# The products with w_in as two row tiles of 64 rows, one per batch, that change over half way through a tile of columns

## The chip, the cores and the metric

One Trainium2 chip, one of its cores. The metric is device time in microseconds (us), median over runs. Engines: PE is TensorE's matmul part, PEld its weight loads, DVE VectorE, ACT ScalarE, POOL GpSimd, SP the engine that issues most DMAs. PE's clock in the records has two levels, 1.2 and 2.4 GHz; a granted share of 1.00 is the upper one.

## What is computed

Attention with a soft cap on the scores, then two MLPs without biases, all in float32. Cut to what matters:

```python
# q, k, v: (2, 12, 448, 64); x: (896, 768); w_in: (768, 2048); w_out: (2048, 768), two pairs of them
scores = cap * np.tanh((q @ k.T) / sqrt(64) / cap)
x = softmax(scores) @ v                  # heads side by side: 896 tokens x 768
h = x @ w_in1;  x = np.maximum(h, 0)**2 @ w_out1
h = x @ w_in2;  x = h / (1 + np.exp(-h)) @ w_out2
```

The change is in `h = x @ w_in` of both layers.

## The kernel before, in words

**Attention** takes the first 97 us of the span. It works on pairs of heads: a head has 64 features, so the two heads of a pair lie in partitions 0 to 63 and 64 to 127, and the score products (L470) are made as two row tiles of 64 rows, one per head, in plain float32. The products with v (L477), with the last rows (L467, L489) and the sums (L498) are made as column tiles or 64x64 tiles. The result x lies transposed in SBUF: 12 blocks of 128 features x 448 tokens, `x_hi[:, b * KC + kk, :]` with b the batch (2) and kk the block of features (KC = 6).

**Float32 products as three passes.** In the MLPs each operand is split into a high part rounded to float32r and the low rest (`x_hi`, `x_lo`, weights `hi`, `lo`). A product of a 128x128 weight block and a 128x448 block of x is three matmuls into one PSUM bank: hi*hi (L557), hi*lo (L558), lo*hi (L559), each with a weight load of its own. They stand in the helper `passes`.

**The MLP, tiles and order.** A layer is done in two stages (s = 0, 1), each of 8 tiles of 128 columns of w_in (p = 0 to 7, functions `hidden_first` and `hidden`), and then of three groups g of seven products with sums of blocks of w_out (function `model`, 21 products of 4 blocks of 3 matmuls). One tile of columns is 2 batches x 6 blocks x 3 passes = 36 matmuls of 448 columns, into two PSUM banks, one per batch: `ring[2 * (p % 2) + b]`. So even and odd tiles use different pairs of banks. `hidden_first` makes the tiles p = 0 and 1 of layer 0, stage 0, part of them between the last heads of attention. `hidden` makes the other 30 tiles; in one of them (layer 1, stage 0, p = 0, called `fresh`) it also waits for each block of x as it is made.

**What else a tile involves.** SP loads the 384 KB of w_in of a tile (L357), ACT rounds them to `hi` (L716), DVE makes `lo` (L982), which lets PE start the tile (`s_w_lo`, L576). When the tile's last matmul is done (`s_tile`, L594), ACT copies both banks to SBUF (L749, ReLU or SiLU), DVE squares them in layer 0 (L1021), DVE makes sums of neighbours (L1034 to L1049) and ACT and DVE split them into `g_hi`, `g_lo` (L768, L1028) for the products with w_out. `s_h`, which ACT counts up with its copies, frees the banks for the tile after next (L578).

Each engine's order is written out by hand; each waits on semaphores with constant values. On PE, a wait that is not yet met holds everything behind it.

Of the kernel before, what the change touches and what calls it, by code (L numbers as in the profile page):

```python
# [17 lines left out]
def attention_then_two_mlps(nc, q, k, v, cap, w_in1, w_out1, w_in2, w_out2, out):  # L18
# [3 lines left out]
    B, H, S, D = q.shape  # L22
# [5 lines left out]
    PAIRS = B * H // 2  # L28
    KC = DM // P
# [33 lines left out]
    with ctx:  # L63
        def sem(name):
            return ctx.enter_context(nc.semaphore(name))

        def sb(stack, name, shape, dt=F32, side=None):
            return stack.enter_context(nc.sbuf_tensor(name, shape, dt, side=side))
# [50 lines left out]
        with ExitStack() as act_x:  # L119
            sb(act_x, "x_step", [P, BL // 2], side="right")  # L120
            x_hi = sb(act_x, "x_hi", [P, B * KC, S], F32R, side="right")
            x_lo = sb(act_x, "x_lo", [P, B * KC, S], F32R, side="right")
# [6 lines left out]
        ring = [banks[:, i, :] for i in range(4)]  # L129
# [28 lines left out]
        s_x = sem("s_x")  # L158
# [3 lines left out]
        s_w_hi = sem("s_w_hi")  # L162
        s_w_lo = sem("s_w_lo")
        s_tile = sem("s_tile")
        s_prod = sem("s_prod")
        s_h = [sem(f"s_h{i}") for i in range(2)]
        s_square = sem("s_square")
# [64 lines left out]
        def tile_no(layer, s, p):  # L232
            return FC * layer + SF * s + p
# [4 lines left out]
        def item(layer, s, p):  # L238

            return ITEMS * (STAGES * layer + s) + p  # L240
# [4 lines left out]
        def post(layer, s, g, n):  # L245

            return 14 * GROUPS * layer + (5 * g if s == 0 else 5 * GROUPS + 9 * g) + n

        def y_copies(layer, g, n):

            return 2 * (GROUPS * layer + g) + n
# [17 lines left out]
        def tile_split(p):  # L269
            at = (p % 2) * 2 * KC * P  # L270
            return [w_hl[:, at + i * KC * P:at + (i + 1) * KC * P].rearrange("p (k m) -> p k m", m=P)
                    for i in range(2)]
# [183 lines left out]
        def _(pe):  # L456
# [97 lines left out]
            def passes(dst, w, kk, mov_hi, mov_lo, start, stop, onto=False):  # L554

                hi, lo = w
                pe.matmul(dst, hi[:, kk, :], mov_hi, start=start, stop=False, skip_group_check=onto)  # L557
                pe.matmul(dst, hi[:, kk, :], mov_lo, start=False, stop=False, skip_group_check=onto)  # L558
                return pe.matmul(dst, lo[:, kk, :], mov_hi, start=False, stop=stop, skip_group_check=onto)  # L559
# [15 lines left out]
            def hidden(layer, s, p):  # L575
                pe.wait_ge(s_w_lo, item(layer, s, p) + 1)  # L576
                if p >= 2:
                    pe.wait_ge(s_h[layer], B * (SF * s + p - 1))  # L578
                else:
                    before = (layer, s - 1) if s else (layer - 1, STAGES - 1)  # L580
                    pe.wait_ge(s_post, post(*before, 2, 0))
                    if s == 1:
                        pe.wait_ge(s_y_act, y_copies(layer, 2, 0))
                fresh = layer == 1 and s == 0 and p == 0

                order = [(kk, b) for kk in (0, 3, 1, 4, 2) for b in range(B)] + [(5, 1), (5, 0)]
                for n, (kk, b) in enumerate(order):
                    if fresh:
                        ready = 4 * (n // 4) + (2, 3, 1, 4)[n % 4] if n >= 8 else 4 * (n // 4 + 1)
                        pe.wait_ge(s_x, PAIRS + ready)  # L590
                    last = passes(ring[2 * (p % 2) + b][:, 0:S], tile_split(p), kk,
                                  x_hi[:, b * KC + kk, :], x_lo[:, b * KC + kk, :],
                                  n < B, n >= B * KC - B)
                last.then_inc(s_tile, 1)  # L594

            def model(layer, s, g, n):
# [48 lines left out]
            for layer in range(2):  # L645
                for s in range(STAGES):
                    for p in range(2 if layer + s == 0 else 0, SF):
                        hidden(layer, s, p)
                    for g in range(GROUPS):
                        for n in range(NP):  # L650
                            model(layer, s, g, n)
# [664 lines left out]
```

## Time and profile before

| what | value |
|---|---|
| time, median of 2 runs | 533.47 us (533.16 and 533.79) |
| span of the profiled execution, first to last instruction | 530.5 us |
| the runs' times less that span | 2.7 to 3.3 us |
| PE busy | 521.6 us (98%), 2628 matmuls |
| weight loads busy | 440.2 us (83%) |
| DVE, ACT, POOL busy | 363.4, 261.1, 77.5 us |
| granted TensorE clock, mean | 0.999 |

The times listed are those of the two runs; the profiled execution has no other time of its own here than one of this kind, so what lies around its span is some 3 us. Busy time of an engine is that in which at least one of its instructions runs. Matmuls overlap in the records: a new one starts before the one before it is through, so their rate is read from start to start, and their duration also holds the time that the last column takes to come out.

### The profile page before, as it was taken

The page shows a single profiled execution, that of the slowest core. Times are in us where ns is not written, and L with a number is a line of the kernel's source. Part 1 is how long each engine was busy: PE and PEld are TensorE (multiplying, and loading weights), DVE is VectorE, ACT ScalarE, POOL GpSimd, SP SyncE. Part 2 cuts the span into 40 slices and gives each one's busy share as a digit, 9 for nine tenths or more (in the row PEclk, how much of TensorE's full clock was granted, in tenths as well). Part 3 has the DMA queues.
Part 4 walks back from the last instruction along what each step waited for, and adds up shares of the span by engine and source line. Part 5 has one row for each costly group of instructions (what it writes and reads, how often), then busy time and mean ns, then how long its engine had stood idle before and what let it go on. Part 6 is the DMA issues. An engine that isn't in the chain of part 4 may idle for free.

```text
span 530.5 us, 7104 instructions
## 1 busy us (share of the span) xinstructions
PE 521.6 (98%) x2628; PEld 440.2 (83%) x2628; DVE 363.4 (69%) x627; ACT 261.1 (49%) x404; POOL 77.5 (15%) x52
## 2 busy tenths in 40 slices
PE   7999999999999999999999999999999999999996
PEld 5333334799999999999999999999999999999996
DVE  3388888797778644677789845556865345568986
ACT  4999997155444322444445344454533144454330
POOL 1999999000000000000000000000000000000000
PEclk9999999999999999999999999999999999999999
DMA  8799611152202202422021025202121241020546
GB/s 221 193 241 226 179 44 32 29 140 59 80 0 80 59 2 59 140 59 65 15 80 39 22 61 139 61 14 67 41 65 34 61 138 34 27 80 2 122 69 97
DMA packets 82181, 42.17 MB, mean 79 GB/s; under 512 B 26848, under 2 KB 79072, under 8 KB 82144
## 3 DMA queue, kind: packets, MB, share of 16 engines
q1 hardware_dynamic: 77984, 40.32, 29.7%
q10 hardware_dynamic: 4128, 1.38, 1.1%
q8 instruction: 21, 0.34, 0.3%
q14 instruction: 16, 0.13, 0.1%
q0 software_dynamic: 32, 0.00, 0.0%
HBM read 38.93 MB, written 2.75 MB: 79 GB/s over the span
## 4 chain that ended last, share of the span: by engine, by line
PE 95%; ACT 3%; issue 1%; DVE 1%; POOL 0%; ACTq 0%; POOLq 0%
PE banks L557 27%; PE banks L558 27%; PE banks L559 27%; PE banks L477 4%; PE banks L470 4%; PE banks L498 2%; PE banks L467 1%; ACT prob L690 1%; ACT prob L683 1%; PE banks L524 1%; PE banks L489 1%; DVE asum L924 0%; ACT prob L680 0%; DVE den_s L916 0%; POOL cap_b L421 0%
## 5 line engine op out<-in xcount | busy, mean ns | idle before, releaser
L557 PE MATMUL banks<-x_hi,w_hl 128*128 128x448 f32 x384 | 139.5, 363 | 0.0
L558 PE MATMUL banks<-x_lo,w_hl 128*128 128x448 f32 x384 | 138.8, 362 | 0.0
L559 PE MATMUL banks<-x_hi,w_hl 128*128 128x448 f32 x384 | 138.7, 361 | 0.0
L557 PE MATMUL banks<-g_hi,w_hl 128*128 128x448 f32 (+1 forms) x340 | 122.8, 361 | 0.0
L559 PE MATMUL banks<-g_hi,w_hl 128*128 128x448 f32 (+1 forms) x340 | 122.3, 360 | 0.0
L558 PE MATMUL banks<-g_lo,w_hl 128*128 128x448 f32 (+1 forms) x340 | 122.1, 359 | 0.0
L557 PEld LDWEIGHTS banks<-x_hi,w_hl 128*128 128x128 f32 x384 | 72.1, 188 | 6.1 <-issue 1.4
L559 PEld LDWEIGHTS banks<-x_hi,w_hl 128*128 128x128 f32 x384 | 71.9, 187 | 5.3
L558 PEld LDWEIGHTS banks<-x_lo,w_hl 128*128 128x128 f32 x384 | 71.9, 187 | 4.4
L982 DVE TENSOR_TENSOR w_hl<-w_raw,w_hl 128x768 fp32r<-128x768 f32 x32 | 31.9, 997 | 55.4 <-ACT w_hl L716 55.3
L559 PEld LDWEIGHTS banks<-g_hi,w_hl 128*128 128x128 f32 x340 | 63.8, 188 | 4.6
L557 PEld LDWEIGHTS banks<-g_hi,w_hl 128*128 128x128 f32 x340 | 63.8, 188 | 4.3 <-DVE w_hl L987 0.4
L749 ACT ACTIVATE work<-banks 128x448 f32<-128x448 f32 x64 | 31.3, 541 | 73.3 <-PE banks L559 64.3
L558 PEld LDWEIGHTS banks<-g_lo,w_hl 128*128 128x128 f32 x340 | 63.7, 187 | 4.1
L729 ACT ACTIVATE w_hl<-w_raw 128x512 fp32r<-128x512 f32 x60 | 37.4, 627 | 42.2 <-PE banks L559 40.5
L768 ACT ACTIVATE g_hi<-work 128x448 fp32r<-128x448 f32 x80 | 43.1, 572 | 27.5 <-DVE work L1049 21.6
L987 DVE TENSOR_TENSOR w_hl<-w_raw,w_hl 128x512 fp32r<-128x512 f32 x60 | 40.9, 687 | 18.7 <-ACT w_hl L729 17.7
L1028 DVE TENSOR_TENSOR g_lo<-work,g_hi 128x448 fp32r<-128x448 f32 x80 | 48.3, 620 | 6.5 <-ACT g_hi L768 5.2
L768 ACT ACTIVATE g_hi<-t_sum 128x448 fp32r<-128x448 f32 x32 | 18.5, 579 | 48.0 <-DVE t_sum L1040 24.5
L690 ACT ACTIVATE prob<-prob,cap_a 128x1792 f32<-128x1792 f32 (+1 forms) x24 | 38.5, 1603 | 0.8
L1021 DVE TENSOR_TENSOR work<-work 128x448 f32<-128x448 f32 x32 | 18.6, 622 | 27.3 <-ACT work L749 27.3
L683 ACT ACTIVATE prob<-banks,qk_scale 128x896 f32<-128x896 f32 x36 | 34.6, 994 | 2.7 <-PE banks L470 2.7
(68 smaller groups left out, 526.4 us busy)
## 6 DMA issues: line engine op xcount, KB each, us to landing
w_raw<-in_moe_w_in_dram SPq DMA_DIRECT2D x32, 384.0 KB, 3.4
w_raw<-in_moe_w_out_dram SPq DMA_DIRECT2D x24, 512.0 KB, 5.3
qk_raw<-in_k_dram SPq DMA_DIRECT2D x44, 112.0 KB, 3.3
qk_raw<-in_q_dram SPq DMA_DIRECT2D x44, 112.0 KB, 3.3
v_t<-in_v_dram SPq DMA_DIRECT2D x24, 96.0 KB, 3.3
out_dram<-rows SPq DMA_DIRECT2D x38, 56.0 KB, 2.2
qk_raw<-in_k_dram ACTq DMA_DIRECT2D x4, 112.0 KB, 3.2
qk_raw<-in_q_dram ACTq DMA_DIRECT2D x4, 112.0 KB, 4.2
```

The source lines that it names most:

```text
L470: last = pe.matmul(banks[:, score_bank(j, u) + h, 0:S], qk_f[j.par][rp, u * P:u * P + P], qk_f[j.par][rp, S:2 * S], start=True, stop=True)
L557: pe.matmul(dst, hi[:, kk, :], mov_hi, start=start, stop=False, skip_group_check=onto)
L558: pe.matmul(dst, hi[:, kk, :], mov_lo, start=False, stop=False, skip_group_check=onto)
L559: return pe.matmul(dst, lo[:, kk, :], mov_hi, start=False, stop=stop, skip_group_check=onto)
L683: act.activation(chunk_of(j, u), banks[:, score_bank(j, u):score_bank(j, u) + 2, 0:S], ACT.Tanh, scale=qk_scale[:, 0:1]).then_inc(s_ring, 1)
L690: act.activation(t, t, ACT.Exp, scale=cap_a[:, 0:1]).then_inc(s_exp, 1)
L729: act.activation(prod_split(g, n)[0], prod_source(g, n), ACT.Copy).then_inc(s_w_hi, 1)
L749: act.activation(work[2 * (p % 2) + b][:, :], ring[2 * (p % 2) + b][:, 0:S], ACT.Relu if layer == 0 else ACT.Silu).then_inc(s_h[layer], 1)
L768: act.activation(g_hi[:, q, i, :], g_source(q)[:, :], ACT.Copy).then_inc(s_g_hi, 1)
L982: dve.tensor_tensor(lo, tile_raw(p), hi.bitcast(F32), ALU.subtract).then_inc(s_w_lo, 1)
L987: dve.tensor_tensor(lo, prod_source(g, n), hi.bitcast(F32), ALU.subtract).then_inc(s_w_lo, 1)
L1028: dve.tensor_tensor(g_lo[:, q, i, :], g_source(q)[:, :], g_hi[:, q, i, :].bitcast(F32), ALU.subtract).then_inc(s_g, 1)
```

## The change

All calls of `hidden` but the `fresh` one go to a new function `hidden_halves`. It makes the same products with contraction over 64 rows in place of 128, as two row tiles (rows 0 to 63 and 64 to 127, `top` = 0 and 1). In the first turn rows 0 to 63 belong to batch 0 and rows 64 to 127 to batch 1; in the second turn it is the other way round. Between the turns PE waits, by the new semaphore `s_half`, until its own last matmuls of the first turn into both banks are done. A tile then has 72 matmuls in 36 pairs. The order of blocks within a tile becomes 0 to 5.

```diff
+        s_half = sem("s_half")
...
                 fresh = layer == 1 and s == 0 and p == 0
+                if not fresh:
+                    hidden_halves(layer, s, p)
+                    return
 
                 order = [(kk, b) for kk in (0, 3, 1, 4, 2) for b in range(B)] + [(5, 1), (5, 0)]
                 for n, (kk, b) in enumerate(order):
-                    if fresh:
-                        ready = 4 * (n // 4) + (2, 3, 1, 4)[n % 4] if n >= 8 else 4 * (n // 4 + 1)
-                        pe.wait_ge(s_x, PAIRS + ready)
+                    ready = 4 * (n // 4) + (2, 3, 1, 4)[n % 4] if n >= 8 else 4 * (n // 4 + 1)
+                    pe.wait_ge(s_x, PAIRS + ready)
...
+            def hidden_halves(layer, s, p):
+
+                hi, lo = tile_split(p)
+                first_halves = tile_no(layer, s, p) - 2 - (1 if layer == 1 else 0)
+                for turn in range(2):
+                    if turn == 1:
+                        pe.wait_ge(s_half, 2 * (first_halves + 1))
+                    for kk in range(KC):
+                        for n, (w, x) in enumerate(((hi, x_hi), (hi, x_lo), (lo, x_hi))):
+                            for top in ((0, 1), (1, 0))[turn]:
+                                b = turn ^ top
+                                rp = slice(D * top, D * top + D)
+                                last = pe.matmul(ring[2 * (p % 2) + b][:, 0:S], w[rp, kk, :],
+                                                 x[rp, b * KC + kk, :],
+                                                 start=turn == 0 and kk == 0 and n == 0,
+                                                 stop=turn == 1 and kk == KC - 1 and n == 2)
+                                if turn == 0 and kk == KC - 1 and n == 2:
+                                    last.then_inc(s_half, 1)
                 last.then_inc(s_tile, 1)
```

## Rows read from the trace of the kernel before

**Rows 1.** The page: busy time by engine, and the chain that ended last.

```profile
PE 521.6 (98%) x2628; PEld 440.2 (83%) x2628; DVE 363.4 (69%) x627; ACT 261.1 (49%) x404; POOL 77.5 (15%) x52
...
PE 95%; ACT 3%; issue 1%; DVE 1%; POOL 0%; ACTq 0%; POOLq 0%
```

**Rows 2.** Busy time by stretch: seven tiles, then 21 products; columns as its second line.

```profile
core 0: us, PE busy (x) PEld busy (x) DVE busy (x) ACT busy (x) POOL busy (x), PEclk, DMA share, GB/s
208.70:258.70 50.00, 50.00 (x252) 46.86 (x251) 36.83 (x60) 23.82 (x44) 0.00 (x0) 1.00 0.27 74
259.10:309.40 50.30, 50.30 (x252) 46.81 (x251) 43.23 (x75) 22.90 (x41) 0.00 (x0) 1.00 0.13 37
```

**Rows 3.** All that PE waited for: us in total, times, longest us.

```profile
PE banks L524 <- POOL warm_t L422: 2.2, 1, 2.2
PE banks L467 <- ACT prob L683: 1.0, 2, 0.6
PE banks L498 <- DVE asum L924: 0.6, 1, 0.6
PE banks L477 <- ACT prob L690: 0.5, 2, 0.2
PE banks L470 <- DVE qk_f L886: 0.3, 1, 0.3
```

**Rows 4.** Timeline inside a tile: start us, us, engine, line, operation, tiles, shape.

```profile
150.26 0.36 PE L559 MATMUL banks<-x_hi,w_hl 128*128 128x448 f32 x1
150.26 0.19 PEld L557 LDWEIGHTS banks<-x_hi,w_hl 128*128 128x128 f32 x1
150.46 0.36 PE L557 MATMUL banks<-x_hi,w_hl 128*128 128x448 f32 x1
150.46 0.19 PEld L558 LDWEIGHTS banks<-x_lo,w_hl 128*128 128x128 f32 x1
150.66 0.36 PE L558 MATMUL banks<-x_lo,w_hl 128*128 128x448 f32 x1
```

**Rows 5.** Timeline near the end: the products of 256 columns.

```profile
523.29 0.28 PE L557 MATMUL banks<-g_hi,w_hl 128*128 128x256 f32 x1
...
524.00 0.28 PE L557 MATMUL banks<-g_hi,w_hl 128*128 128x256 f32 x1
```

**Rows 6.** Timelines of PE and of its loads, a score product in two row tiles.

```profile
60.25 0.65 PE L470 MATMUL banks<-qk_f 64*128 64x448 f32 x2
61.11 0.54 PE L470 MATMUL banks<-qk_f 64*128 64x448 f32 x2
...
60.25 0.30 PEld L470 LDWEIGHTS banks<-qk_f 64*128 64x128 f32 x4 [0.70 <-issue]
60.73 0.19 PEld L470 LDWEIGHTS banks<-qk_f 64*128 64x128 f32 x2 [0.18 <-issue]
61.11 0.19 PEld L470 LDWEIGHTS banks<-qk_f 64*128 64x128 f32 x2 [0.18 <-issue]
61.48 0.19 PEld L470 LDWEIGHTS banks<-qk_f 64*128 64x128 f32 x2 [0.18 <-issue]
```

**Rows 7.** Timelines of PE and its loads where the array's tiling changes.

```profile
91.05 0.36 PE L559 MATMUL banks<-x_hi,w_hl 128*128 128x448 f32 x1
91.34 0.60 PE L498 MATMUL banks<-asum,ones 128*64 128x448 f32 x2
...
96.94 0.48 PE L557 MATMUL banks<-x_hi,w_hl 128*128 128x448 f32 x1
97.26 0.36 PE L558 MATMUL banks<-x_lo,w_hl 128*128 128x448 f32 x1
```

**Rows 8.** Timelines of DVE, PE and its loads where PE had to wait for DVE.

```profile
164.64 0.68 DVE L987 TENSOR_TENSOR w_hl<-w_raw,w_hl 128x512 fp32r<-128x512 f32 x1
...
165.37 0.19 PEld L557 LDWEIGHTS banks<-g_hi,w_hl 128*128 128x128 f32 x1
165.48 0.19 PEld L558 LDWEIGHTS banks<-g_lo,w_hl 128*128 128x128 f32 x1
165.68 0.36 PE L558 MATMUL banks<-g_lo,w_hl 128*128 128x448 f32 x1
```

**Rows 9.** Timeline of the loads: the first score products, after PE's queue was empty.

```profile
7.40 0.33 PEld L470 LDWEIGHTS banks<-qk_f 64*128 64x128 f32 x4 [0.21 <-issue]
```

More of the change, by code:

```diff
@@ L593, in hidden @@
                                   n < B, n >= B * KC - B)
+                last.then_inc(s_tile, 1)
+            def hidden_halves(layer, s, p):
[15 more added lines that the diff above has]
+                                    last.then_inc(s_half, 1)
                 last.then_inc(s_tile, 1)
```

## The prediction

> **What bounds the kernel now.** I read the page first: PE is busy for 98% of the span and 95% of the chain that ended last is PE [rows 1]. Then the list of PE's waits: 4.6 us in all, every one before 97 us, in attention [rows 3]. In the MLPs nothing makes PE wait for more than a fraction of a matmul. Then the busy time by stretch: seven tiles of columns take 50.0 us, 252 matmuls, with the clock at 1.00 and DVE at 74%, ACT at 48% [rows 2]. So from about 97 us on the time is the number of matmuls times their distance from start to start, and what is to be read is that distance.
>
> It is 0.20 us: 50.0 us / 250 steps, and 150.26, 150.46, 150.66 in the timeline [rows 2, 4]. 448 columns at 2.4 GHz, one a cycle, are 186.7 ns, so each matmul costs 13 ns above its stream. The load of the next weights begins as the matmul begins (150.26 and 150.26), and takes 0.19 us; it lies wholly beside the matmul [rows 4]. With 256 columns the distance is (524.00 - 523.29) / 6 = 0.118 us against a stream of 0.107 [rows 5]: the surplus is 11 ns there, so nearly the same for a short matmul as for a long one, though in the short one the load's 0.19 us would not even fit. The length of the load does not set the distance.
>
> **What the change removes, adds and moves.** 32 tiles, less the two of `hidden_first` and the `fresh` one: 29 tiles change, 29 x 36 = 1044 matmuls become 1044 pairs. If the two of a pair run beside each other, each pair takes the place of one matmul, and the columns streamed per tile stay the same. Nothing can be won from the streams; only the surplus of 13 ns could go.
>
> (1) The distance of pairs. Row tiles are in this trace already: score products, plain float32, [rows 6]. Two matmuls start within 0.01 us of each other (0.54 us covers both), two loads likewise, and a pair follows a pair after (61.48 - 60.73) / 2 = 0.375 us. There every matmul streams its 448 columns at two cycles each, 373.3 ns, so the surplus per pair is 2 ns. This shows that two row tiles run side by side with weights of their own. It does not show them with float32r at one column a cycle, and from it come the two ends: a pair every 0.189 us (186.7 + 2, the surplus of [rows 6]) or every 0.200 us (the 13 ns of [rows 4], which each row tile pays for itself, both at once). For other ends: 0.207, if the later of the two adds its delay. I take 0.200: the surplus belongs to this data format and rate, as far as the rows tell. It is nearly the same at 256 columns [rows 5], as if each matmul paid it once. Term: 0 us, bounds -11.5 (1044 x 11 ns) and +7.3 (1044 x 7 ns).
>
> (2) The wait half way. The first turn's last matmuls end 0.36 us after they start [rows 4]; that is when s_half can be complete. A PE that waited for DVE took 165.37 - (164.64 + 0.68) = 0.05 us from the end of DVE's instruction to the load [rows 8]. After a load into an empty array the first matmul is 0.48 long instead of 0.36 [rows 7]: its stream begins 0.12 later. Sum 0.36 + 0.05 + 0.12 = 0.53 us from the start of the last pair to the stream of the next; without the wait it is 0.20 [rows 4]. Cost 0.33 us. Nothing covers it: the wait stands on PE, which works in order, and behind it are queued the second turn's 36 matmuls, then the next tile. 29 x 0.33 = 9.6 us. Bounds: below, if only the array must run empty, as at a change of tiling (0.20, next term), 5.8 us; above, 0.45 each with a slower start, 13 us.
>
> (3) After such a wait PE's queue is empty, and the instructions come one by one. At the first scores, where that was so too, four loads of one pair's two passes span 0.33 us, against 0.30 where they had been queued [rows 9, 6]: the second row tile starts 0.03 us late. The second tile carries that lag to the end of the tile's second turn, and the next tile's first turn is waited for by its later half. 29 x 0.03 = 0.9 us; bounds 0 and 2.9 (0.1 us, the 0.11 between two loads of [rows 8]).
>
> (4) Changes of tiling. Whole array to row tiles and back, 8 in all (layer 0, stage 0: before p = 2 and before the products with w_out; stage 1: two; layer 1, stage 0: after the fresh tile and after p = 7; stage 1: two). In [rows 7] the last whole-array matmul starts at 91.05, the next of another tiling at 91.34, 0.09 past the usual 0.20, and the load must come before the stream: for 128 columns of weights 0.12 more, the 0.48 against 0.36. So 0.21 each, 8 x 0.21 = 1.7 us; bounds 0.7 and 2.5.
>
> (5) Other engines. A tile takes 7.55 instead of 7.2 us. ACT's and DVE's work per tile is unchanged, with 26% idle on DVE [rows 2], and PE waits for neither [rows 3], so longer tiles give them more room. The DMAs of w_in keep their order. The other order of blocks costs nothing, since x is there. PE issues four instructions per pair instead of two; between two loads that come from an empty queue lie 0.11 us with one matmul and a wait between them [rows 8], and the pair's four stay within its 0.20 by the same rate or faster. Cost 0; what is lost if the issue does not keep up is under the rivals.
>
> Sum: 0 + 9.6 + 0.9 + 1.7 = 12.2 us. Against the span: 530.5 + 12.2 = 542.7; the runs' median lies 533.5 - 530.5 = 3.0 above it, so 545.7 us, +2.3%. A measurement of this kernel tells about 2%, 10.7 us, from no change; the sum is just beyond it.
>
> The Trainium skill has a rule for the wait: TensorEngine Tiling, Gotcha 1: PSUM Pressure, says that different row tiles cannot access the same PSUM bank at the same time and that the program has to see to it. No row here shows what happens otherwise; the two batches' banks and the wait half way follow it.
>
> **The rivals.**
>
> Rival A, not slower: the surplus goes. Two row tiles cover for each other while one takes over its new weights, and a pair comes every 0.189 us. For it: tiled matmuls have a surplus of 2 ns [rows 6]. Against it: those stream at half the rate per matmul, which alone could hide 13 ns. Price -11.5 us, which meets the 12.2 of the other terms: span 531.2, time 534.2, within 2%. It decides from a distance of about 0.197 us on, since at 0.1975 the whole is 543 and under +2%. To be faster than before by 2% the waits half way would have to be free as well; the rows leave that nearly no room.
>
> The Trainium skill speaks for Rival A: TensorE: Matmul & The Clock Gate, Part 3, The mechanism, says that a weight load overlaps matmuls in flight only when its row group differs. By that rule the whole-array loads would stand open before each matmul and pairs would hide them. The trace disagrees for loads into the whole array: they begin as the matmul begins and the distance stays at 0.20 [rows 4]; so the rule leaves no more than the 13 ns to be won, Rival A's price.
>
> Rival B: two row tiles do not both run at one column a cycle. In [rows 6] a pair delivers two columns in two cycles, so that rate, one column a cycle over both, is the most that this trace shows. If moving data, the output or a mode of float32r allows no more, a pair takes 2 x 0.20 us. Price 1044 x 0.20 = 209 us: 755 us. Against it: nothing in the scores' rows hints at a shared limit.
>
> Rival C: the loads of a pair, or the issue of its four instructions, take turns. A load's successor can start after 0.11 us [rows 8], two are 0.22 per pair, 22 ns more than 0.20: 1044 x 0.022 = 23 us, 569 us. Against it: in [rows 6] the loads of both tiles run at the same time.
>
> Rival D: the later tile's start adds to each pair, 0.207: +7.3 us, 553 us.
>
> **How the numbers follow.** Forecast 0.55 (pairs at 0.198 to 0.203; 542 to 550), Rival A with all distances under 0.197: 0.20, D 0.08, C 0.06, B 0.07, others 0.04. The range runs from just under A's 534.2 to beyond D's 553: 533 to 556, which leaves out B, C and the remainder. Slower by over 2% (above 544.1): most of the forecast's part (0.38), and D, C, B: 0.60. Within 2%: A and the rest of the forecast's part: 0.37. Faster: 0.03.
>
> **What would show it.** In the profile after: 3672 matmuls (2628 + 1044) and PE busy below 98%; in a changed tile pairs of 64-row matmuls within 0.01 to 0.04 us of each other and 0.20 from pair to pair (A: 0.189, B: 0.40, C: 0.22); between the turns a gap of 0.53 us from start to start of the streams, 29 times; tiles 7.5 to 7.6 us apart; the w_out stretch unchanged at 50.3 us. The forecast is wrong if the distance of pairs is not 0.20, or if the step half way is not near 0.33 us.

## The result and the profile after

The changed kernel takes 544.51 us (544.24 to 544.79, 2 runs) against 533.47: ratio 1.0214, 95% interval 1.0179 to 1.0249. Measured again (after_again, below), it was 544.64 against 532.34, ratio 1.0232 (1.0218 to 1.0246). It is slower by 11.0 us in the first measurement and 12.3 in the second; the first interval reaches below 2%, the second lies above it. The span of the profiled execution is 542.4 us, 11.9 above that of before.

The page has the expected matmuls, 2628 + 1044, and PE busy for almost as large a share as before (97.8% of the span against 98.3%) [rows 1]. Section 1, and the engines' part of section 4:

```profile
PE 530.7 (98%) x3672; PEld 436.8 (81%) x3672; DVE 363.6 (67%) x627; ACT 261.1 (48%) x404; POOL 77.5 (14%) x52
...
PE 94%; ACT 3%; issue 1%; DVE 1%; POOL 0%; ACTq 0%; POOLq 0%
```

PE's share tells nothing of the loss, since a matmul's record runs on while the engine already waits. The loss shows in start times. PE's timeline inside a turn, then over the change of halves of two tiles (start us, us, and so on as in [rows 4]):

```profile
214.08 0.36 PE L611 MATMUL banks<-x_hi,w_hl 64*128 64x448 f32 x2
214.28 0.36 PE L611 MATMUL banks<-x_lo,w_hl 64*128 64x448 f32 x2
214.48 0.36 PE L611 MATMUL banks<-x_hi,w_hl 64*128 64x448 f32 x2
...
214.68 0.36 PE L611 MATMUL banks<-x_hi,w_hl 64*128 64x448 f32 x2
214.88 0.36 PE L611 MATMUL banks<-x_lo,w_hl 64*128 64x448 f32 x2
215.08 0.93 PE L611 MATMUL banks<-x_hi,w_hl 64*128 64x448 f32 x4
215.85 0.36 PE L611 MATMUL banks<-x_lo,w_hl 64*128 64x448 f32 x2
...
222.66 0.93 PE L611 MATMUL banks<-x_hi,w_hl 64*128 64x448 f32 x4
```

The reader is to see three things. Both matmuls of a pair start together (x2, 0.36 us for the two; the trace has them 1 to 6 ns apart, mostly 3). A pair follows a pair after 0.20 us: 214.28, 214.48, 214.68, 214.88, 215.08, the distance that single whole-array matmuls had [rows 4]. And at 215.08 a merged row of four lasts 0.93 us: the last pair of the first turn, a hole, and the first pair of the second. The same row comes again 222.66 - 215.08 = 7.58 us later, where tiles were 7.2 us before; from the starts in the trace a tile is 7.57. The loads show the hole itself. Timeline of the loads:

```profile
215.54 0.19 PEld L611 LDWEIGHTS banks<-x_hi,w_hl 64*128 64x128 f32 x2 [0.47 <-PE banks L611]
215.65 0.19 PEld L611 LDWEIGHTS banks<-x_lo,w_hl 64*128 64x128 f32 x2
```

The first load of the second turn starts at 215.54, 0.46 after the last pair, released by PE's own line. Over the whole kernel (what the loads of line 611 waited for: us, times):

```profile
  PE banks L611: 13.5, 29
  issue: 1.2, 4
```

29 times, as counted in the prediction. The products with w_out keep their rate; the busy time by stretch gives this row for a stretch of the length of that in [rows 2]:

```profile
264.80:315.10 50.30, 50.30 (x253) 47.10 (x252) 43.32 (x75) 22.91 (x41) 0.00 (x0) 1.00 0.13 37
```

And where the tiling of the array changes, the next start comes 0.29 to 0.30 us after the last and its record is 0.11 longer, as in [rows 7]. PE's timeline on entering and on leaving the tiles of a stage:

```profile
203.70 0.37 PE L560 MATMUL banks<-g_hi,w_hl 128*128 128x448 f32 x1
204.00 0.48 PE L611 MATMUL banks<-x_hi,w_hl 64*128 64x448 f32 x2
...
264.50 0.37 PE L611 MATMUL banks<-x_hi,w_hl 64*128 64x448 f32 x2
264.79 0.47 PE L558 MATMUL banks<-g_hi,w_hl 128*128 128x448 f32 x1
265.10 0.36 PE L559 MATMUL banks<-g_lo,w_hl 128*128 128x448 f32 x1
```

### The profile page after: what moved, and what is told of

It is laid out like the page before. It is cut to its first block, busy times and chain, and to the rows that moved or that the text cites. A ratio compares the mean times of both kernels' runs of the same rounds, so it can differ in the third digit from the quotient of the medians.

```text
span 542.4 us, 9192 instructions
## 1 busy us (share of the span) xinstructions
PE 530.7 (98%) x3672; PEld 436.8 (81%) x3672; DVE 363.6 (67%) x627; ACT 261.1 (48%) x404; POOL 77.5 (14%) x52
## 4 chain that ended last, share of the span: by engine, by line
PE 94%; ACT 3%; issue 1%; DVE 1%; POOL 0%; ACTq 0%; POOLq 0%
PE banks L611 40%; PE banks L558 14%; PE banks L560 14%; PE banks L559 14%; PE banks L478 4%; PE banks L471 4%; PE banks L499 2%; ACT prob L706 2%; PE banks L468 1%; ACT prob L713 1%; PE banks L525 1%; PE banks L490 1%; ACT prob L703 0%; DVE asum L947 0%; DVE den_s L939 0%
## 5 line engine op out<-in xcount | busy, mean ns | idle before, releaser
L611 PE MATMUL banks<-x_hi,w_hl 64*128 64x448 f32 x1392 | 204.8, 364 | 2.7
L611 PEld LDWEIGHTS banks<-x_hi,w_hl 64*128 64x128 f32 x1392 | 129.8, 184 | 23.4 <-PE banks L611 13.5
L611 PE MATMUL banks<-x_lo,w_hl 64*128 64x448 f32 x696 | 125.6, 359 | 0.0
L611 PEld LDWEIGHTS banks<-x_lo,w_hl 64*128 64x128 f32 x696 | 65.5, 184 | 4.2
L471 PE MATMUL banks<-qk_f 64*128 64x448 f32 x144 | 30.9, 556 | 1.6 <-DVE qk_f L909 1.6
L739 ACT ACTIVATE w_hl<-w_raw 128x768 fp32r<-128x768 f32 x32 | 27.1, 845 | 9.2 <-PE banks L560 9.2
```

The costliest lines, as they stand in the source:

```text
L471: last = pe.matmul(banks[:, score_bank(j, u) + h, 0:S], qk_f[j.par][rp, u * P:u * P + P], qk_f[j.par][rp, S:2 * S], start=True, stop=True)
L611: last = pe.matmul(ring[2 * (p % 2) + b][:, 0:S], w[rp, kk, :], x[rp, b * KC + kk, :], start=turn == 0 and kk == 0 and n == 0, stop=turn = ...
```

## The experiments

Theory: the distance of pairs is that of single matmuls, so the change wins nothing; the loss is 29 waits of PE for its own matmuls, 0.37 us each as the profile after has them (7.57 - 7.20), and 8 changes of tiling, 0.2 us each. Rivals: the pairs, their doubled issue or loads cost time and the wait is only where it shows; or the change of tiling costs nothing. Separate from that: whose are the 13 ns above the stream?

| kernel | us | before, same chip | ratio and interval |
|---|---|---|---|
| no_cross | 533.91 | 532.44 | 1.0026 (1.0016 to 1.0036) |
| wait_only | 542.05 | 532.44 | 1.0181 (1.0164 to 1.0198) |
| four_turns | 566.14 | 532.44 | 1.0635 (1.0618 to 1.0653) |
| covered | 539.80 | 532.44 | 1.0138 (1.0121 to 1.0155) |
| odd_tiles | 544.71 | 532.58 | 1.0237 (1.0218 to 1.0257) |
| after_again | 544.64 | 532.34 | 1.0232 (1.0218 to 1.0246) |
| one_inc | 543.69 | 532.34 | 1.0214 (1.0200 to 1.0228) |
| bf16_parts | 512.95 | 532.34 | 0.9629 (0.9614 to 0.9644) |

The expectations were written from 533.5 for the kernel before; in these measurements it took about 1 us less, so differences are compared. bench ran once, 576.76 us, and is read by its trace alone. Between the traces of kernels that are alike in attention, that part alone differs by up to 0.6 us. Where a small term matters, the text therefore also takes the sum over the MLPs, from the start of the last matmul of attention to that of the last matmul of all: 429.4 us before, 441.6 in the changed kernel, 12.1 more.

**no_cross**, the tiling without the wait:

```diff
                 for turn in range(2):
-                    if turn == 1:
-                        pe.wait_ge(s_half, 2 * (first_halves + 1))
...
-                                last = pe.matmul(ring[2 * (p % 2) + b][:, 0:S], w[rp, kk, :],
+                                last = pe.matmul(ring[2 * (p % 2) + top][:, 0:S], w[rp, kk, :],
...
-                                if turn == 0 and kk == KC - 1 and n == 2:
-                                    last.then_inc(s_half, 1)
```

> Leaves out the change over: in both turns row tile 0 writes the bank of batch 0 and row tile 1 that of batch 1, so each bank gets halves of both batches; the same 72 matmuls and loads per tile, no wait between the turns. Theory (29 waits of 0.37 us and 8 changes of tiling of 0.2 us make the whole loss): the tile falls from 7.57 to 7.20 us, pairs stay 0.200 apart, time 544.5 - 29 x 0.37 = 533.8 us, and from the other side 533.5 + 8 x 0.2 = 535.1 us; so 533.8 to 535.1. Rival (the pairs themselves, their issue or the doubled loads cost something, and the wait is only where it shows): the tile stays above 7.3 us and the time above 538 us.

Measured: 1.47 us over the kernel before. Busy time by stretch over a stage's eight tiles (columns as in [rows 2]):

```profile
202.40:260.00 57.60, 57.60 (x577) 53.78 (x576) 38.51 (x63) 24.68 (x45) 0.00 (x0) 1.00 0.28 79
```

The stretch is as long as 288 steps of 0.200. From the trace, the first pair starts at 202.40 and the first product with w_out at 260.21: 57.81 us are 288 steps of 0.200 and one change of tiling of 0.21. The kernel before takes 57.60 for the same 288 steps. Pairs, doubled issue and doubled loads cost nothing; the rival falls.

What is left are the 8 changes of tiling. In the starts of this trace and of the changed kernel's each costs 0.206 to 0.208 us, 1.65 in all. That the times show 1.47 has a reason in the kernel before: there PE is late by 0.2 us in all in three places of the products with w_out, because it waits for DVE's low parts. One is in [rows 8]; timeline of the loads at another:

```profile
273.51 0.19 PEld L557 LDWEIGHTS banks<-g_hi,w_hl 128*128 128x128 f32 x1 [0.24 <-DVE w_hl L987]
```

Neither no_cross nor the changed kernel has these waits; wait_only, below, still has them.

**wait_only**, the wait without the tiling (an edit of the kernel before):

```diff
...
+                    if n == B * KC // 2 and not fresh:
+                        halves = tile_no(layer, s, p) - 2 - (1 if layer == 1 else 0)
+                        pe.wait_ge(s_half, 2 * (halves + 1))
                     last = passes(ring[2 * (p % 2) + b][:, 0:S], tile_split(p), kk,
...
+                    if not fresh and B * KC // 2 - B <= n < B * KC // 2:
+                        last.then_inc(s_half, 1)
```

> The kernel before, whole-array matmuls, with nothing of the change but the wait: after three of the six blocks of both batches PE waits for its own last two matmuls, in the same 29 tiles. Theory: a wait of PE for its own matmuls costs 0.37 us however the array is tiled: 533.5 + 29 x 0.37 = 544.2 us. Rival (the wait is dear because two row tiles have to be refilled, and a whole array would lose only the 0.2 us of a change of tiling): 533.5 + 29 x 0.2 = 539.3 us. If the prediction's separate sum of 0.33 us holds for the whole array: 543.0 us.

Measured: +9.61 us, 9.61 / 29 = 0.331 us per wait. That is the prediction's own sum for the wait, and less than the 0.37 that I then expected. From the starts in the trace it is 0.335 on average. PE's timeline around one wait:

```profile
214.24 0.36 PE L559 MATMUL banks<-x_lo,w_hl 128*128 128x448 f32 x1
214.44 0.37 PE L560 MATMUL banks<-x_hi,w_hl 128*128 128x448 f32 x1
214.87 0.47 PE L558 MATMUL banks<-x_hi,w_hl 128*128 128x448 f32 x1
215.18 0.36 PE L559 MATMUL banks<-x_lo,w_hl 128*128 128x448 f32 x1
```

Here the next matmul starts 0.43 after the last one, and the one after it 0.31 later: 0.74 for two steps that take 0.40 without the wait, 0.34 lost. In the changed kernel the first number was 0.46. The two parts done alone, 1.47 and 9.61, add up to 11.1 us of the 12.3 that after_again measured for the whole change. 1.2 us are missing, 0.04 per wait. In the traces a wait between row tiles costs 0.369 us and one of the whole array 0.335, so 1.0 us of it is the waits' own; the next experiment asks why.

**one_inc**, one count in place of two:

```diff
-                        pe.wait_ge(s_half, 2 * (first_halves + 1))
+                        pe.wait_ge(s_half, first_halves + 1)
...
-                                if turn == 0 and kk == KC - 1 and n == 2:
+                                if turn == 0 and kk == KC - 1 and n == 2 and top == 1:
```

> The changed kernel, but only the later of the two last matmuls of the first turn counts s_half up, and PE waits for one count in place of two. In the changed kernel the load behind the wait starts 0.091 us after the end of the matmul it waits for, in the whole-array kernel with the wait 0.066 us. Theory (two counts 3 ns apart take turns, the second 25 ns late): the load starts 0.066 us after the end, the tile falls from 7.567 to 7.54 us, the time by 29 x 0.026 = 0.75 us against after_again. Rival (the 25 ns belong to the two row tiles, not to the counts): no difference.

Measured: 543.69 against 544.64 for the changed kernel on the same chip, -0.95 us. The intervals of the two ratios overlap (up to 1.0228, and from 1.0218), so the times alone would not settle 1 us; the trace does, by the load behind the wait. Timeline of the loads, and the matching row of PE's:

```profile
215.49 0.19 PEld L611 LDWEIGHTS banks<-x_hi,w_hl 64*128 64x128 f32 x2 [0.44 <-PE banks L611]
```

```profile
215.06 0.91 PE L611 MATMUL banks<-x_hi,w_hl 64*128 64x448 f32 x4
```

215.49 - 215.06 = 0.43 instead of 0.46, and the merged row is 0.91 instead of 0.93. Tile to tile it is 7.54 us, from the starts in the trace; the median over the 29 places is 428 ns from the last pair to the load, against 455. Both kernels wait for the later matmul, so the second count by itself costs 27 ns. The Trainium skill, TensorE: Matmul & The Clock Gate, Part 3, The cost: per-tile semaphore tail, says that counts of row tiles that end together are written one after the other, some 26 ns each, and that a single one on the last matmul will do. The trace agrees, with its 27 ns.

**four_turns**, three waits per tile:

```diff
-                for turn in range(2):
-                    if turn == 1:
-                        pe.wait_ge(s_half, 2 * (first_halves + 1))
-                    for kk in range(KC):
+                for quarter in range(4):
+                    turn = quarter % 2
+                    if quarter > 0:
+                        pe.wait_ge(s_half, 6 * first_halves + 2 * quarter)
+                    blocks = range(3 * (quarter // 2), 3 * (quarter // 2) + 3)
+                    for kk in blocks:
...
```

> The changed kernel with three changes over per tile in place of one (three blocks of 64 rows per turn, four turns), so three waits per tile; the same products, the same result. Theory: two more waits in each of 29 tiles, 58 x 0.37 = 21.5 us: 566.0 us, tile 8.31 us. Rival (part of the cost stands once per tile, such as the start of a tile with an empty queue): under 560 us.

Measured: 566.14. PE's timeline has the three holes of one tile:

```profile
226.84 0.93 PE L613 MATMUL banks<-x_hi,w_hl 64*128 64x448 f32 x4
...
229.01 0.93 PE L613 MATMUL banks<-x_hi,w_hl 64*128 64x448 f32 x4
...
231.18 0.93 PE L613 MATMUL banks<-x_hi,w_hl 64*128 64x448 f32 x4
```

2.17 us from hole to hole for nine pairs, 1.80 of them at 0.20: 0.37 per wait, again. In all, (566.14 - 532.44 - 1.47) / 87 = 0.370 us. The cost goes with the number of waits, and none of it stands once per tile.

**odd_tiles**, fewer waits and more changes of tiling:

```diff
-                if not fresh:
+                if p % 2 == 1:
                     hidden_halves(layer, s, p)
...
-                first_halves = tile_no(layer, s, p) - 2 - (1 if layer == 1 else 0)
+                first_halves = tile_no(layer, s, p) // 2 - 1
```

> Row tiles in the odd tiles of columns alone (p = 1, 3, 5, 7, in layer 0, stage 0 p = 3, 5, 7): 15 tiles with a wait, and the array's tiling changes before and after each, 30 changes. The other tiles are made as before the change. Theory (0.37 us per wait, 0.2 us per change of tiling): 533.5 + 15 x 0.37 + 30 x 0.2 = 545.0 us. Rival (a change of tiling is hidden or costs nothing, the 12 us are waits and something per pair): 533.5 + 15 x 0.41 = 539.7 us.

Measured: +12.13 us with half the waits (runs from 543.87 to 546.0; the profiled one is the shortest). 15 x 0.37 = 5.6; the other 6.6 us over 30 changes are 0.22 each by the median, and 0.208 by the starts in the trace. PE's timeline at one of them:

```profile
218.59 0.37 PE L612 MATMUL banks<-x_hi,w_hl 64*128 64x448 f32 x2
218.88 0.47 PE L558 MATMUL banks<-x_hi,w_hl 128*128 128x448 f32 x1
219.19 0.36 PE L559 MATMUL banks<-x_lo,w_hl 128*128 128x448 f32 x1
```

0.29 + 0.31 us for two steps, 0.20 lost (0.208 on average). A change of tiling costs about 0.2 us whichever way it goes.

**covered**, the wait with work ahead of it:

```diff
...
+                begun = p > (2 if layer + s == 0 else (1 if (layer, s) == (1, 0) else 0))
+                work = [(0, kk, p) for kk in range(1 if begun else 0, KC)]
+                if p < SF - 1:
+                    work += [(0, 0, p + 1)]
+                work += [(1, kk, p) for kk in range(KC)]
+                this = p
+                for turn, kk, p in work:
+                    if p != this:
+                        tile_waits(layer, s, p)
+                    if (turn, kk) == (1, 0):
                         pe.wait_ge(s_half, 2 * (first_halves + 1))
...
```

`tile_waits` holds the waits for a tile's weights and banks that stood at the head of `hidden`.

> The changed kernel with the three pairs of the next tile's first block of the first turn put ahead of the wait, where the next tile is of this kind too: 25 of 29 tiles. They go to the other two banks and take 0.6 us, more than the 0.57 us from the last pair's start to the next stream. Theory: these 25 waits cost nothing: 544.5 - 25 x 0.37 = 535.3 us. If the next tile's weights or banks come too late in the middle of a tile, PE waits for DVE or ACT there and the gain is smaller: over 538 us. Rival (PE's queue runs empty anyway at every wait instruction): 544 us.

Measured: 539.80, so 7.36 us over the kernel before, not the 1.8 of the expectation. The second case of the expectation came: the next tile's weights are late in the middle of a tile. PE's timeline at one such place, and DVE's:

```profile
228.69 0.37 PE L623 MATMUL banks<-x_hi,w_hl 64*128 64x448 f32 x2
229.25 0.47 PE L623 MATMUL banks<-x_hi,w_hl 64*128 64x448 f32 x2 [0.19 <-DVE w_hl L1017]
229.56 0.37 PE L623 MATMUL banks<-x_lo,w_hl 64*128 64x448 f32 x2
```

```profile
228.24 0.96 DVE L1017 TENSOR_TENSOR w_hl<-w_raw,w_hl 128x768 fp32r<-128x768 f32 x1
```

DVE finishes the low parts of the weights at 229.20, the matmul starts at 229.25. From the starts in the trace: in 7 tiles this loses 0.47 us (3.3 in all), in 14 more 0.07 (1.0; in all 21 the load starts 0.05 us after DVE's low parts), the four last tiles of the stages, which have no next, keep a hole of 0.36 (1.4), and 1.65 are the changes of tiling. That is 7.4 us, less the 0.2 of DVE's waits that are gone here too, against 7.36 measured. Behind the covering pairs the wait for s_half itself leaves no hole in any of the 25 tiles. So the wait can be hidden, but with this order of work on DVE another takes its place; and no_cross shows that nothing under 533.9 was to be had that way.

**bench**, the distance of equal matmuls by type, columns and tiling, ahead of attention:

```diff
...
+            def bench_whole(t, n, times):
+                for _ in range(times):
+                    pe.matmul(ring[0][:, 0:n], t[:, 0:P], t[:, 0:n], start=True, stop=True)
+
+            def bench_tiles(t, n, times):
+                for _ in range(times):
+                    for h in range(2):
+                        rp = slice(D * h, D * h + D)
+                        pe.matmul(ring[h][:, 0:n], t[rp, 0:P], t[rp, 0:n], start=True, stop=True)
...
```

> The kernel before with groups of 20 equal matmuls put ahead of attention, each with a load of 128 columns of weights, all writing one bank or, as row tiles, two: whole array float32 448 columns (10), float32r 512, 448, 384, 320, 256, bfloat16 512, 448, 256, then pairs of 64-row tiles float32r 448, bfloat16 448, float32r 256. Read: distance from start to start, less columns / 2.4 GHz. Theory (the 13 ns belong to the one-column-a-cycle stream with a load beside it, and not to the tiling): float32 whole array 375 ns per record, as the row tiles in attention; float32r 448 at 200 whole and in pairs; bfloat16 448 at 189 if it is float32r's own, at 200 if it is the rate's. Rival (the surplus is a share of the stream, 3% or more): it grows with the columns, from 11 ns at 256 to 15 at 512; against that a fixed surplus: 11 to 13 at all sizes.

Groups of its matmuls by shape (w_raw holds float32, w_hl float32r, w_sum bfloat16; busy us, mean ns of one):

```profile
L534 PE MATMUL banks<-w_raw 128*128 128x448 f32 x20 | 7.7, 539 | 0.0
L534 PE MATMUL banks<-w_hl 128*128 128x512 f32 x20 | 5.1, 408 | 0.0
L540 PE MATMUL banks<-w_hl 64*128 64x448 f32 x40 | 4.3, 367 | 0.0
...
L534 PE MATMUL banks<-w_hl 128*128 128x448 f32 x20 | 4.2, 365 | 0.0
L540 PE MATMUL banks<-w_sum 64*128 64x448 bf16 x40 | 4.0, 350 | 0.0
L534 PE MATMUL banks<-w_sum 128*128 128x448 bf16 x20 | 3.9, 352 | 0.0
...
L534 PE MATMUL banks<-w_hl 128*128 128x256 f32 x20 | 2.6, 283 | 0.0
L534 PE MATMUL banks<-w_sum 128*128 128x256 bf16 x20 | 2.3, 273 | 0.0
```

The busy time of a group is 19 distances and one duration: bfloat16, 448 columns, (3.9 - 0.35) / 19 = 0.187 us, float32r (4.2 - 0.37) / 19 = 0.202. The medians of the start-to-start distances, less the stream of one column a cycle:

| | 512 | 448 | 384 | 320 | 256 |
|---|---|---|---|---|---|
| float32r, whole array | 227 - 213 = 14 | 203 - 187 = 16 | 173 - 160 = 13 | 147 - 133 = 14 | 120 - 107 = 13 |
| bfloat16, whole array | 216 - 213 = 3 | 189 - 187 = 2 | | | 109 - 107 = 2 |

Float32 over the whole array has 376 ns for two cycles a column, 373: 3 above. Pairs of row tiles at 448 columns come every 203 ns in float32r, as single whole-array matmuls do here (0.200 in the kernel), and every 189 in bfloat16. So the 13 ns are a fixed sum per float32r matmul with its load, not a share of its stream, not a matter of the rate of one column a cycle and not of tiling. Whether the matmul or its load makes them is not separated: every matmul here has a load, and a load of float32r weights takes 0.19 us against 0.10 in bfloat16.

**bf16_parts**, the kernel before with the other type:

```diff
-F32R = mybir.dt.float32r
+F32R = mybir.dt.bfloat16
```

and without the `.bitcast(F32)` where the high parts are read back. Each part then holds fewer bits than in float32r, so the products are not quite those of the kernel before.

> The kernel before with bfloat16 in place of float32r for all high and low parts of x, g and the weights: fewer bits of each product are kept, whole-array matmuls, same count and order. Theory (the 13 ns above the stream are float32r's own, bfloat16 has 2.5 in the groups of bench): 2172 matmuls x 0.011 = 23.9 us less, 508.6 us, tile 6.81 us. Rival (in the kernel, with ACT and DVE at work beside it, something else holds the distance at 0.200): 532.5 us. If DVE or ACT comes to hold PE at the faster rate: 510 to 520 us with waits of PE for them.

Measured: 512.95, 19.4 us less than before, ratio 0.9629. PE's timeline in a tile, and the busy time of a stretch of tiles:

```profile
209.97 0.35 PE L558 MATMUL banks<-x_lo,w_hl 128*128 128x448 bf16 x1
210.16 0.35 PE L559 MATMUL banks<-x_hi,w_hl 128*128 128x448 bf16 x1
210.35 0.35 PE L557 MATMUL banks<-x_hi,w_hl 128*128 128x448 bf16 x1
210.54 0.35 PE L558 MATMUL banks<-x_lo,w_hl 128*128 128x448 bf16 x1
```

```profile
209.40:250.40 41.00, 41.00 (x218) 21.23 (x217) 32.38 (x54) 21.04 (x39) 0.00 (x0) 1.00 0.27 75
```

Matmuls come every 0.19 us and the loads are busy for half of the time (21.23 of 41.00) instead of 94% [rows 2]. These 19.4 us are 4.5 short of the 23.9 expected. A tile takes 6.81 us, as expected, 36 steps of 0.189. From the starts in the trace, eight holes in the stretches of products with w_out cost 3.5 us together, and from the last matmul's start to the end of the span it is 5.9 us instead of 4.6, where the chain that ended last is DVE's. The holes are the third case of the expectation: PE waits for DVE's low parts of w_out, which cost the kernel before 0.2 us in all. From the list of PE's waits, and what the loads of line 557 waited for:

```profile
PE banks L557 <- DVE w_hl L987: 2.1, 6, 0.4
```

```profile
  DVE w_hl L987: 8.6, 19
```

The first counts whole idle stretches of PE alone, the second the idle time of the loads in 19 places, part of which runs beside matmuls. This version is faster than both kernels, at the price in bits; it owes nothing to the change.

**after_again** is the changed kernel itself.

> The changed kernel again, to stand on the same chip as one_inc: 1.021 times the kernel before, as in the first measurement.

It came out at 1.0232, so 0.18 points more than in the first two runs, inside their interval.

## Why the prediction was right

Forecast 545.7, measured 544.51: the forecast's case, not a rival.

(1) Distance of pairs, 0 us: right. no_cross has 288 pairs in 57.6 us. The reason given was that the 13 ns belong to the data format and rate. By bench it is the format, of matmul and load together: bfloat16 at the same rate has 2. Rival A's hope, the 2 ns of the attention pairs, came from float32 and not from their tiling. Rivals B and C (limits of the pair's output, loads or issue) have no trace in the result, nor has D: the later matmul of a pair does not add its 3 ns.

The rule of the Trainium skill named under Rival A (TensorE: Matmul & The Clock Gate, Part 3, The mechanism), that a load overlaps matmuls only when its row group differs, is not borne out here: whole-array and row-tile loads alike run beside the matmuls, and the pace is 0.200 us for both. The same section also has loads pulled ahead into a background weight buffer, whatever their rows; the prediction left that out, and the trace is in line with it.

(2) The wait half way, 0.33 us: right for a wait of PE as such, 0.331 in wait_only (0.335 by its trace). Between row tiles it is 0.369, and 0.342 with one count; the 7 ns left over are not explained.

(3) The lag of the second row tile after an empty queue, 29 x 0.03 = 0.9 us: the sum was right by luck and the step is wrong. Behind the wait both loads start together (x2 at 215.54; 3 or 4 ns apart in all 29 places, and so are the matmuls behind them). What costs 0.03 us is the second count on s_half, as one_inc shows, and it stands before the load, not after it. Steps 2 and 3 together were put at 0.36 us and measured 0.37.

(4) Changes of tiling, 8 x 0.21 = 1.7 us: right. 0.206 to 0.208 each by the starts in the traces of no_cross, of the changed kernel and of odd_tiles. The times give 1.47 us for the 8 of no_cross, since DVE's waits of the kernel before are gone there.

(5) Other engines at nothing: right but for 0.2 us. The prediction took from [rows 3] that PE waits for DVE nowhere in the MLPs, though its own [rows 8] show such a place; the changed kernel has none of the three. The four_turns kernel, with tiles of 8.3 us, keeps to the same arithmetic.

Sum predicted 12.2 us. The terms as the traces have them are 29 x 0.369 = 10.70, 8 x 0.208 = 1.66 and -0.22 for DVE's waits that are gone, together 12.1, which is what the MLPs grew by. 11.9 lie between the profiled spans, 11.0 between the first medians, 12.3 in after_again. One sign named in advance was too weak to see: PE busy below 98% came as 97.8% against 98.3%.

## What to carry to other kernels

Two row tiles in place of one whole-array matmul stream the same columns in the same time, 0.200 us a step here, so splitting a contraction over 128 rows wins nothing. If the tiles must exchange banks, each exchange is a wait of TensorE for its own results. It costs 0.33 to 0.37 us here, unless other matmuls whose operands are ready stand in between; and only the last matmul should count. Before trying to hide the surplus of each matmul, measure whose it is: here it was the data type's.

## What the runs showed of the hardware

- A float32r matmul with its load costs a fixed 13 to 16 ns above its columns at 2.4 GHz, at 256 to 512 columns in the whole array and at 448 in row tiles; bfloat16 2 to 3 ns, float32 3 ns (bench). Why is open. Float32 loads take as long, 0.19 us, but lie beside matmuls of two cycles a column.
- Two counts on a semaphore from matmuls that start 3 ns apart delay the waiting load by 27 ns more than one count does (455 against 428 ns, one_inc).
- TensorE's four instructions per pair, 50 ns each on average, were issued without any loss (no_cross).
- A wait of TensorE for itself costs 0.33 us with the whole array (wait_only), more than a change of tiling, 0.206 to 0.208 (no_cross, odd_tiles), which needs no semaphore.
